# Memory attention and two mixtures: w_out loaded side by side into w1's place, two of its chunks split on GpSimd, and a new order of calls

**Profiler page.** One profiled execution on the slowest core, in us unless ns is written; L12 is line 12 of the kernel. 1 busy time (PEld: TensorE's weight loads), 2 busy tenths in 40 slices (PEclk: granted clock), 3 DMA queues, 4 the chain that ended last, 5 costly groups with the idle time before them and its releaser, 6 DMA issues.

```text
span 715.9 us, 11263 instructions
## 1 busy us (share of the span) xinstructions
PE 701.8 (98%) x4278; PEld 645.9 (90%) x4278; DVE 416.2 (58%) x811; ACT 279.5 (39%) x657; POOL 232.1 (32%) x255
## 2 busy tenths in 40 slices
PE   6999999899999999999999999999999999999998
PEld 6788888799998999999989989899899898998986
DVE  5888878887755212277664665346664266661532
ACT  4667657776633222255522324112433034240210
POOL 1566495865740000055440333102422004340000
PEclk8999999999999999999999999999999999999999
DMA  6542432322001000011210023100122001111002
GB/s 172 156 114 80 119 90 68 107 57 57 20 1 60 1 1 0 1 60 60 60 60 1 0 74 103 59 0 0 59 88 88 0 0 59 60 57 44 15 0 73
DMA packets 44340, 37.99 MB, mean 53 GB/s; under 512 B 32912, under 2 KB 33936, under 8 KB 44304
## 3 DMA queue, kind: packets, MB, share of 16 engines
q1 hardware_dynamic: 42672, 36.18, 17.1%
q10 hardware_dynamic: 1632, 1.34, 0.6%
HBM read 35.15 MB, written 2.36 MB: 52 GB/s over the span
## 4 chain that ended last, share of the span: by engine, by line
PE 94%; DVE 2%; DMA 1%; ACT 1%; ACTq 0%; POOL 0%; SPq 0%; issue 0%
PE ps L1603 27%; PE ps L1564 25%; PE ps L1529 9%; PE ps L1544 7%; PE ps L1344 6%; PE ps L1352 4%; PE ps L1401 4%; PE ps L1448 4%; PE ps L1424 3%; PE ps L1294 1%; PE ps L1437 1%; DMA stage<-in_moe_w_out_dram 1%; PE ps L1332 1%; DVE ht_lo L975 1%; PE ps L1404 0%; ACT acc L727 0%
## 5 line engine op out<-in xcount | busy, mean ns | idle before, releaser
L1603 PE MATMUL ps<-ht_lo,ht_hi 128*128 128x512 f32 x288 | 112.2, 390 | 0.0
L1603 PE MATMUL ps<-ht_hi,ht_lo 128*128 128x512 f32 x288 | 112.2, 390 | 0.0
L1603 PE MATMUL ps<-ht_hi 128*128 128x512 f32 x288 | 112.0, 389 | 0.0
L680 POOL TENSOR_TENSOR wb_hi_too<-stage 128x512 f32<-128x512 f32 x8 | 10.4, 1298 | 245.2 <-PE ps L1564 124.9
L727 ACT ACTIVATE ht_lo_too<-ps 128x256 f32<-128x256 f32 (+1 forms) x32 | 13.1, 410 | 135.2 <-PE ps L1564 135.2
L1250 DVE SCALAR_TENSOR_TENSOR acc<-ps,dpe,acc 128x512 f32<-128x512 f32 x27 | 20.2, 750 | 76.3 <-PE ps L1603 76.3
L1603 PEld LDWEIGHTS ps<-ht_hi 128*128 128x128 f32 x288 | 54.1, 188 | 11.3
L1603 PEld LDWEIGHTS ps<-ht_hi,ht_lo 128*128 128x128 f32 x288 | 54.1, 188 | 10.9
L1603 PEld LDWEIGHTS ps<-ht_lo,ht_hi 128*128 128x128 f32 x288 | 54.1, 188 | 10.6
L727 ACT ACTIVATE ht_hi<-ps 128x384 fp32r<-128x384 f32 (+5 forms) x128 | 55.1, 454 | 21.5 <-PE ps L1424 18.0
L1220 DVE SCALAR_TENSOR_TENSOR ht_lo<-ht_lo_too,ht_hi 128x256 fp32r<-128x256 f32 (+1 forms) x96 | 53.2, 581 | 17.5 <-ACT ht_hi L944 16.3
(11 more groups left out here) (223 smaller groups left out, 1921.7 us busy)
## 6 DMA issues: line engine op xcount, KB each, us to landing
stage<-in_moe_w_dram SPq DMA_DIRECT2D x47, 512.0 KB, 3.7
q_sb<-in_q_dram SPq DMA_DIRECT2D x16, 128.0 KB, 2.4
v_sb<-in_v_dram SPq DMA_DIRECT2D x16, 128.0 KB, 2.7
out_dram<-acc SPq DMA_DIRECT2D x8, 256.0 KB, 2.0
k_sb<-in_k_dram SPq DMA_DIRECT2D x14, 128.0 KB, 2.3
stage<-in_moe_w_out_dram SPq DMA_DIRECT2D x3, 512.0 KB, 4.2
stage<-in_moe_w_dram ACTq DMA_DIRECT2D x1, 512.0 KB, 6.1
z_sb<-in_z_prev_dram SPq DMA_DIRECT2D x8, 64.0 KB, 3.4
```

The lines of the kernel that those rows point to most:

```text
L1603: i_ = pe.matmul(ps[:, 4 + m % 4, :], ht[x][:, at:at + P], x2b[y][:, ff * 512:(ff + 1) * 512], start=i == 0 and (x, y) == PASSES[0], stop= ...
```

**Starting point.**

| | us |
|---|---|
| median of 3 runs | 719.4 |
| the profiled execution's own time | 717.84 |
| its span in the trace | 715.9 |
| TensorE (PE) busy | 701.8 (98%) |
| VectorE (DVE) busy | 416.2 (58%) |
| ScalarE (ACT) busy | 279.5 (39%) |
| GpSimd (POOL) busy | 232.1 (32%) |

**Reference program.**

```python
scores = where(causal, -1e9, q @ k.T / 8); a = softmax(scores)     # B=2, H=8, S=576, D=64
phi = where(x > 0, x, exp(x) - 1) + 1
attn = g * (phi(q) @ M_prev) / (phi(q) . z_prev + 1e-6) + (1 - g) * (a @ v)
x = attn as 1152 x 512
x = ((x @ w1) * (x @ w2)) @ w3 @ w_out                             # w1, w2: 512x1024; w3: 1024x1024; w_out: 1024x512
out = sum_e p[:, e] * (relu(x @ moe2_w1[e]) @ moe2_w2[e])           # 4 experts, p: normalised domain_probs
```

**Patch.**

- w_out's four chunks no longer pass through the two staging buffers. Each is loaded to a place of its own in the memory of `wa` that w1 will fill later: three by ScalarE's queue right behind the first block of w3, the fourth by SyncE's queue once that block has landed.
- The rests of chunks 1 and 3 are made on GpSimd, those of 0 and 2 on VectorE. The first block of w1 is split only when all four rests are made.
- The second block of w3 is loaded to the free second staging buffer without a wait.
- The last three b pieces accumulate in banks 0, 1 and 2, which the scores used, and no longer in `W_BANK`. The single wait for all eight products ahead of `gated(1)` becomes one wait for each bank.
- The orders of calls on SyncE, GpSimd, ScalarE, VectorE and TensorE are written anew. Counts of semaphores follow, and the reload of `wb` with w2 waits for the reads of w_out by semaphore.

```diff
+        def b_bank(u):
+            return W_BANK if u < FT - 3 else u - (FT - 3)
...
+        wo_raw = [w32[c % 2][:, c // 2 * 1024:(c // 2 + 1) * 1024] for c in range(4)]
...
             def load_w_out(c):
-                if c == 1:
-                    sp.wait_ge(w3_done, 2)
-                else:
-                    sp.wait_ge(wb_lo, c - 1)
-                load_stage(1 - c % 2, wo_v[c])
+                sp.wait_ge(ld_stage[0], 16)
+                sp.dma_start(wo_pair(c), wo_v[c]).then_inc(ld_wo[c], 16)
             def load_w3(m):
-                if m < 3:
-                    sp.wait_ge(wb_lo, m + 2)
+                if m == 1:
+                    pass
...
-            load_q(0); load_beta(); load_z(0); load_m(0); load_w_out(1); load_w_out(2); load_q(1); load_w_out(3)
-            load_k(1); load_w3(1); load_w3(2); load_z(1); load_v(0); load_w1(0); load_q(2); load_k(2); load_w3(3)
+            load_z(0); load_q(0); load_beta(); load_m(0); load_w3(1); load_w_out(3); load_v(0); load_q(1); load_w3(2)
+            load_z(1); load_k(1); load_m(1); load_w1(0); load_q(2); load_k(2); load_w3(4); load_v(1); load_w3(3)
...
+            def w_out_rest(c):      # on GpSimd
+                pool.wait_ge(wb_hi, c + 1)
+                w = slice(c * 1024, (c + 1) * 1024)
+                pool.tensor_tensor(wb[1][:, w], wo_raw[c], f(wb[0][:, w]), ALU.subtract).then_inc(wo_lo[c], 1)
...
-            phi_min(0); z_products(0); phi_norm(0); zero_memory(); normalize(0, 0); normalize(0, 1); zero_pads()
+            phi_min(0); zero_memory(); z_products(0); w_out_rest(1); w_out_rest(3); normalize(0, 0); phi_norm(0)
...
-            act.dma_start(stage_pair(1), wo_v[0]).then_inc(ld_stage[1], 16)
+            for c in range(3):
+                act.dma_start(wo_pair(c), wo_v[c]).then_inc(ld_wo[c], 16)
...
-            w3_part(0, 1); exponential(0, 0); gate_exp(); exponential(0, 1); w_out_chunk(1); exponential(0, 2)
-            exponential(0, 3); exponential(0, 4); w_out_chunk(2); exponential(0, 5); exponential(0, 6); w_out_chunk(3)
+            w_out_chunk(0); exponential(0, 0); exponential(0, 1); w_out_chunk(1); exponential(0, 2); exponential(0, 3)
+            exponential(0, 4); w_out_chunk(2); w_out_chunk(3); exponential(0, 5); exponential(0, 6); exponential(0, 7)
...
             def b_piece(u, c):
...
+                elif c == 0 and b_bank(u) == W_BANK:
+                    pe.wait_ge(ab0_made, u)
                 elif c == 0:
-                    pe.wait_ge(ab0_made, u)
-                m = piece(wb, u, c)
+                    pe.wait_ge(exp_done, tiles(STEPS - 1))
+                m = piece(wb, u, c, b_bank(u))
...
-            q_transposes(0); k_transposes(0); keep_awake(10); w3_transposes(0, 0); w3_transposes(0, 1); scores(0, 0); scores(0, 1)
-            w_products(0, 0); scores(0, 2); scores(0, 3); scores(0, 4); scores(0, 5); w_products(0, 1); scores(0, 6)
-            w_products(0, 2); scores(0, 7); w_products(0, 3); scores(0, 8); k_transposes(1); q_transposes(1)
+            keep_awake(20); q_transposes(0); k_transposes(0); keep_awake(10); w3_transposes(0, 0); w3_transposes(0, 1)
+            scores(0, 0); scores(0, 1); scores(0, 2); scores(0, 3); scores(0, 4); scores(0, 5); scores(0, 6)
+            w_products(0, 0); w_products(0, 1); w_products(0, 2); w_products(0, 3); scores(0, 7); scores(0, 8)
...
             def gated(t):
...
+                        else:
+                            pe.wait_ge(ab0_made, FT - (2, 1, 0, 0)[bank])
...
             pe.wait_ge(x_lo, STEPS)
-            pe.wait_ge(ab0_made, AHEAD)
```

More of the change, by code:

```diff
@@ L215, in memory_attention_two_moe_kernel @@
         ld_stage = [sem("ld_stage0"), sem("ld_stage1")]
+        ld_wo = [sem(f"ld_wo{c}") for c in range(4)]
+        wo_lo = [sem(f"s_wo{c}_lo") for c in range(4)]
         const_made = sem("const_made")
@@ L406, in stage_pair, with wo_pair @@
             return stage[s][:, :].rearrange("p (t n) -> p t n", t=2)
+        def wo_pair(c):
+            return wo_raw[c].rearrange("p (t n) -> p t n", t=2)
         def w3_rows(n):
@@ L636, in w1_chunk @@
                     pool.wait_ge(w_done, FT - 1)
+                if c == 0:
+                    for s in wo_lo:
+                        pool.wait_ge(s, 1)
                 w = slice(c * 1024, (c + 1) * 1024)
@@ L654, in _ @@
[L654 to L658, removed]
@@ new lines, in _ @@
+            zero_pads(); values(0); phi_min(1); normalize(0, 1); normalize(0, 2); normalize(0, 3); normalize(0, 4)
+            normalize(0, 5); normalize(0, 6); normalize(0, 7); z_products(1); normalize(0, 8); w1_chunk(0)
+            normalize(1, 0); phi_norm(1); normalize(1, 1); normalize(1, 2); normalize(1, 3); phi_min(2)
+            normalize(1, 4); normalize(1, 5); normalize(1, 6); normalize(1, 7); values(1); normalize(1, 8)
+            z_products(2); w1_chunk(1); output_lo(0); normalize(2, 0); normalize(2, 1); normalize(2, 2)
@@ new lines, in _ @@
+            normalize(2, 3); normalize(2, 4); normalize(2, 5); phi_norm(2); normalize(2, 6); normalize(2, 7)
+            phi_min(3); values(2); z_products(3); normalize(2, 8); w1_chunk(2); output_lo(1); normalize(3, 0)
+            normalize(3, 1); normalize(3, 2); normalize(3, 3); phi_norm(3); normalize(3, 4); normalize(3, 5)
+            normalize(3, 6); phi_min(4); normalize(3, 7); w1_chunk(3); z_products(4); normalize(3, 8); values(3)
+            output_lo(2); normalize(4, 0); normalize(4, 1); normalize(4, 2); phi_norm(4); normalize(4, 3); phi_min(5)
@@ L768, in w_out_chunk @@
             def w_out_chunk(c):
-                loaded, count = ((ld_stage[1], 16), (ld_stage[0], 32), (ld_stage[1], 32), (ld_stage[0], 48))[c]
-                act.wait_ge(loaded, count)
-                copy(wb[0][:, c * 1024:(c + 1) * 1024], stage[1 - c % 2][:, :]).then_inc(wb_hi, 1)
+                act.wait_ge(ld_wo[c], 16)
+                copy(wb[0][:, c * 1024:(c + 1) * 1024], wo_raw[c]).then_inc(wb_hi, 1)
             def w_part(m):
@@ new lines, in _ @@
+            ph_part(0); w3_part(2, 0); phi_exp(1); w3_part(2, 1); prob_part(0, 0, 0); prob_part(0, 1, 0)
+            prob_part(0, 2, 0); exponential(1, 0); prob_part(0, 3, 0); prob_part(0, 4, 0); prob_part(0, 5, 0)
+            w_part(1); prob_part(0, 6, 0); prob_part(0, 6, 1); prob_part(0, 7, 0); exponential(1, 1)
+            exponential(1, 2); prob_part(0, 7, 1); prob_part(0, 8, 0); exponential(1, 3); prob_part(0, 8, 1)
+            exponential(1, 4); exponential(1, 5); exponential(1, 6); exponential(1, 7); k_part(2); exponential(1, 8)
@@ new lines, in _ @@
+            low_rows(0, 0); q_part(2, 0); w3_part(3, 0); q_part(2, 1); w_part(2); w3_part(3, 1); w3_part(4, 0)
+            ph_part(1); low_rows(0, 1); prob_part(1, 0, 0); w3_part(4, 1); prob_part(1, 1, 0); phi_exp(2)
+            prob_part(1, 2, 0); exponential(2, 0); exponential(2, 1); prob_part(1, 3, 0); prob_part(1, 4, 0)
+            prob_part(1, 5, 0); prob_part(1, 6, 0); prob_part(1, 6, 1); exponential(2, 2); w_part(3)
+            exponential(2, 3); prob_part(1, 7, 0); prob_part(1, 7, 1); prob_part(1, 8, 0); exponential(2, 4)
@@ new lines, in _ @@
+            prob_part(1, 8, 1); exponential(2, 5); exponential(2, 6); output_hi(0); exponential(2, 7); k_part(3)
+            exponential(2, 8); low_rows(1, 0); q_part(3, 0); w3_part(5, 0); q_part(3, 1); w_part(4); w3_part(5, 1)
+            w3_part(6, 0); low_rows(1, 1); ph_part(2); phi_exp(3); w3_part(6, 1); prob_part(2, 0, 0)
+            exponential(3, 0); prob_part(2, 1, 0); prob_part(2, 2, 0); exponential(3, 1); exponential(3, 2)
+            prob_part(2, 3, 0); w_part(5); exponential(3, 3); prob_part(2, 4, 0); prob_part(2, 5, 0)
@@ new lines, in _ @@
+            prob_part(2, 6, 0); prob_part(2, 6, 1); exponential(3, 4); prob_part(2, 7, 0); exponential(3, 5)
+            prob_part(2, 7, 1); exponential(3, 6); prob_part(2, 8, 0); prob_part(2, 8, 1); output_hi(1)
+            exponential(3, 7); k_part(4); exponential(3, 8); low_rows(2, 0); q_part(4, 0); q_part(4, 1); w_part(6)
+            w3_part(7, 0); w3_part(7, 1); low_rows(2, 1); ph_part(3); phi_exp(4); output_hi(2); prob_part(3, 0, 0)
+            prob_part(3, 1, 0); prob_part(3, 2, 0); exponential(4, 0); prob_part(3, 3, 0); prob_part(3, 4, 0)
@@ new lines, in _ @@
+            prob_part(3, 5, 0); exponential(4, 1); prob_part(3, 6, 0); prob_part(3, 6, 1); exponential(4, 2)
+            exponential(4, 3); prob_part(3, 7, 0); prob_part(3, 7, 1); exponential(4, 4); prob_part(3, 8, 0)
+            prob_part(3, 8, 1); exponential(4, 5); exponential(4, 6); w2_part(0); k_part(5); w_part(7)
+            exponential(4, 7); low_rows(3, 0); q_part(5, 0); q_part(5, 1); exponential(4, 8); w2_part(1)
+            low_rows(3, 1); ph_part(4); output_hi(3); phi_exp(5); prob_part(4, 0, 0); exponential(5, 0)
@@ new lines, in _ @@
+            prob_part(4, 1, 0); prob_part(4, 2, 0); exponential(5, 1); prob_part(4, 3, 0); exponential(5, 2)
```

(127 more changed lines are left out.)

226 lines of the change are left out of this document (43 added, 183 removed).

**Estimate beforehand.** The prediction took TensorE to bound the kernel, busy 701.8 of 715.9 us; gains of 3, about 1 and 1.2 us sum to 5.2, so 719.4 becomes 714.2 us, with 710 to 719.5 in 8 of 10 cases.

**Outcome.** About level: a run takes 0.47% more time than it did.

The changed kernel takes 721.92 us in the median of 9 runs (719.91 to 724.83), the kernel before 718.9 us in that of 9 runs. The ratio is 1.0047, with a 95% interval of 1.0035 to 1.0058: slower, by about 3.4 us. The profiled execution took 722.59 us, its span is 720.5 us, 4.6 us over that of before, so the trace shows somewhat more than the medians do. Ratios leave out one execution of a later experiment that took 1777.04 us in place of some 716.

The account below looks back on a forecast made before the run.

Parts of the forecast that it names:

- the idle time that was forecast: TensorE's idle time, about 14 us in the kernel before; three places in it were to give 5.2 us.
- The start: First stretch, 6 to 36 us: of some 7 us lost to idle time and lowered clock, 3 us would be won.
- taking two of the four rests of w_out off VectorE relieves it: At the start, where VectorE was tightest (5.90 of 6 us busy from 18 to 24 us); part of the 3 us.
- w3's rests first: At the start: w3's rests go before w_out's, against a 2.6 us wait for w3's block; part of the 3 us.
- the clock would fall once: At the start: scores still go at the pace of maxima and exponentials, so the clock probably still falls once; no separate size.
- The middle: 108 to 144 us: 2.6 us lost to chains through VectorE and GpSimd, of which the new order should recover about 1.
- The end of the b pieces: TensorE's waits of 0.7 and 0.8 us for products of one bank: separate banks remove most, 1.2 us.
- The way to a slower time that I named: 2 MB of loads beside w3's first block delay it and first attention 3 us or more: about 722 us; slower had 0.14.

**Why the prediction was wrong.**

**The main cause.** Short VectorE operations were held while GpSimd worked, and the prediction had no term for that. The new order runs GpSimd's splits of w_out, 2.38 us each, beside the gate and the norms of the first attention step on VectorE. An addition of 8 elements a partition took 1.88 us and one of 10 elements 1.66 us, each until GpSimd's operation ended; without GpSimd beside them they took 0.16 and 0.17 us. Maxima, exponentials and scores stood behind them: TensorE idled 2.57 us and then ran some 6.4 us at a granted clock of 0.50, that is at 1.2 GHz. Later a held addition and a held product stood in front of a 1.69 us wait. With such additions replaced in the first step, by reductions of the same shape that were not held, the changed kernel took 719.2 us in place of 721.92; with those of all eight steps 716.07 us, a ratio of 0.9968 (0.9957 to 0.9978) to the kernel before. The same replacement in the kernel before gave 1.0000 (0.9990 to 1.0010). So these stalls cost the changed kernel about 5.8 us and the other nothing that could be measured, and with the replacement in both the changed one is the faster by about 0.3%. These 0.3% are not the idle time that was forecast: up to 240 us TensorE then idles 10.84 us, against 10.86 in the kernel before, and loses 1.04 us in place of 2.48 to a lower clock.

The Trainium skill, page "SBUF — State Buffer", section "SBUF: two separate sides", says that VectorE and GpSimd share one pair of ports, held by one of them for a whole instruction, where VectorE's operation runs in a two-port mode, or has two SBUF inputs while GpSimd's reads SBUF. The trace agrees for the second kind: a product of 10 elements with two SBUF inputs took 2.16 us beside GpSimd's subtraction. The additions were held too, but that they ran in a two-port mode no run here shows. Reductions and reciprocals were not held, at 0.15 to 0.22 us.

**The start: 3 us forecast as won, 3.0 us lost.** The step that failed is that taking two of the four rests of w_out off VectorE relieves it. I put what GpSimd's operation does to VectorE's short ones beside it at nothing, without a reason; the trace of before held a warning, a rest of 1.97 us beside GpSimd in place of 1.23. From 12 to 24 us VectorE was busy 11.53 us in place of 10.65, though only one rest of w_out and 0.75 us of a second fell in it, in place of three. That w3's rests first would shorten the wait there was right (2.6 to 0.5 us), and so, in the profiled execution, was that the clock would fall once. With the first step's additions replaced, the clock stayed full from 12 to 36 us in the profiled execution, and the first 36 us lost 6.9 us in place of 9.1 before. That execution was one of the two fastest of ten, 2 us under their median, so these 2.2 us are more than a typical execution wins at the start.

**The middle: 1 us forecast as won, 3.1 us more lost between 36 and 216 us.** That a new order should recover something was a hope, not read from rows. With the operations replaced throughout, idle time there fell from 5.77 to 3.35 us, against 2.72 before; of what remains, 1.07 us is a wait behind a rest of w2 on VectorE that took 2.46 us beside GpSimd, in place of 1.23. So the 0.6 us over before are not shown to be the order's.

**The end of the b pieces: 1.2 us forecast.** Right: TensorE's idle time from 216 to 240 us went from 1.50 to 0.00 us.

**The way to a slower time that I named** gave about the right time, 722 us, for a reason that is at most part of it: w3's first block and the first attention step would be delayed by the loads beside them. The first scores did start 2.7 us late (13.00 in place of 10.30 us), and q's transposes 2.4 us. But with two of w_out's chunks and w3's second block held back until q had landed these transposes still began at 8.13 us, and with q ahead of z in SyncE's order at 6.01 us. That brought the time to 720.84 us (ratio 1.0037, 1.0025 to 1.0050): at most a lesser part of the loss.

**What the loads alone do.** With the new loads and banks, but the old orders of calls and all four rests on VectorE, the kernel took 718.86 us (1.0009, 1.0000 to 1.0019). In its profiled execution the end's gain is there (0.31 us idle in place of 1.50); the start loses 0.4 us more than before, with w3's first block landing 6.8 us after its issue in place of 6.1; and a lower clock between 108 and 144 us, which the kernel before does not show there, costs 1.7 us.

Left open: whether the changed kernel with its constants kept, and the short operations placed outside GpSimd's long ones, reaches the 716 us; and what the new order gives with all four rests of w_out on VectorE. Neither was tried.

**What to carry to other kernels.**

Work moved from VectorE to GpSimd is not free for VectorE: look at which short VectorE operations will run beside the long GpSimd one, and what stands behind them in VectorE's order. An operation of a few elements that takes microseconds, as the 1.88 us here in place of 0.16, is a wait and not work; compare its end with the end of GpSimd's operation. And price a stall by the TensorE wait behind it: the six longest held additions in the kernel before, 0.58 to 1.50 us each and 6.0 us in all, cost nothing that could be measured, those of the changed one almost 6 us. Compare ends here too: in the kernel before an addition held for 1.28 us began 0.23 us before TensorE's wait of 1.36 us was over, and the wait stayed when the addition was no longer held.

**What the runs showed of the hardware.**

VectorE's additions of a constant (1.88 us in place of 0.16) and its operations with two SBUF inputs (2.16 us for 10 elements) can be held by GpSimd, but a reduction from SBUF ran its usual 0.82 us while GpSimd worked, and reductions of one element (0.15 us) and reciprocals (0.20 to 0.22 us) took their usual time too. The long form is held as well: a rest of 128 x 1024 with two SBUF inputs took 3.18 us beside a GpSimd operation, and 1.23 us without. One small load ahead in a queue, 64 KB of z spread to all partitions, put the 288 KB of q behind it off by 2.5 us (GpSimd's first operation on q started at 7.90 in place of 5.41 us), though its issue took 0.39 us.
